# Recurrent attention and the first dense expert in one interleaved stage

**Profiler page.** How to read it: one execution, slowest core, us unless ns; L and a number is a source line. 1 busy time by engine, 2 the same in 40 slices (tenths; PEclk the granted TensorE clock), 3 DMA queues, 4 the chain that set the end, 5 groups by cost and what they waited for, 6 DMA issues and landing times.

```text
span 2528.1 us, 42727 instructions
## 1 busy us (share of the span) xinstructions
PE 2307.8 (91%) x17788; PEld 2137.5 (85%) x17788; DVE 1029.7 (41%) x1794; ACT 579.9 (23%) x927; POOL 107.5 (4%) x106
## 2 busy tenths in 40 slices
PE   3566768899899999999999999999999998699998
PEld 3466767888799989989989989989999988699998
DVE  6255553344432332332323323323233223666664
ACT  1011112211111111111111111111111122366664
POOL 0000000000000000000000000000000000122221
PEclk8566667799999999999999999999999999699999
DMA  6744445200000000000000000000000011556561
GB/s 183 195 98 94 94 107 122 75 26 25 1 26 1 25 26 1 26 2 25 25 1 26 26 1 25 11 16 26 1 1 1 1 38 38 205 209 242 199 227 58
DMA packets 151694, 159.74 MB, mean 63 GB/s; under 512 B 82620, under 2 KB 115040, under 8 KB 151538
## 3 DMA queue, kind: packets, MB, share of 16 engines
q1 hardware_dynamic: 146674, 145.14, 19.4%
q0 software_dynamic: 4864, 12.20, 1.3%
HBM read 130.56 MB, written 24.77 MB: 61 GB/s over the span
## 4 chain that ended last, share of the span: by engine, by line
PE 80%; DVE 9%; SPq 5%; DMA 3%; issue 2%; ACT 1%; POOL 0%; POOLq 0%; DVEq 0%; ACTq 0%
PE psG L1099 32%; PE psX L1114 16%; PE psG L1114 8%; PE psA L1114 8%; PE psG L1194 6%; PE psA L1207 6%; DVE sx L704 3%; DVE products L701 2%; SPq L335 1%; SPq L331 1%; SPq L312 1%; DMA r_scratch<-sr 1%; PE psG L1001 1%; PE psA L1001 1%; PE psX L1180 1%
## 5 line engine op out<-in xcount | busy, mean ns | idle before, releaser
L768 DVE SCALAR_TENSOR_TENSOR hl<-psG,hh 128x512 fp32r<-128x512 f32 x384 | 265.8, 693 | 1063.0 <-ACT hh L536 1062.6
L536 ACT ACTIVATE hh<-psG 128x512 fp32r<-128x512 f32 x384 | 230.0, 599 | 1373.8 <-PE psG L1099 1373.8
L1099 PE MATMUL psG<-xh,wl 128*128 128x512 f32 x1152 | 459.6, 399 | 0.0
L1099 PE MATMUL psG<-xl,wh 128*128 128x512 f32 x1152 | 458.4, 398 | 0.0
L1099 PE MATMUL psG<-xh,wh 128*128 128x512 f32 x1152 | 452.6, 393 | 2.3 <-issue 2.0
L1114 PE MATMUL psX<-wh,hh 128*128 128x384 f32 x768 | 261.5, 340 | 0.0
L1114 PE MATMUL psX<-wh,hl 128*128 128x384 f32 x768 | 260.1, 339 | 0.0
L1114 PE MATMUL psX<-wl,hh 128*128 128x384 f32 x768 | 258.4, 336 | 0.0
L1099 PEld LDWEIGHTS psG<-xh,wl 128*128 128x128 f32 x1152 | 218.0, 189 | 47.0
L1099 PEld LDWEIGHTS psG<-xh,wh 128*128 128x128 f32 x1152 | 218.4, 190 | 38.9 <-issue 3.6
L1099 PEld LDWEIGHTS psG<-xl,wh 128*128 128x128 f32 x1152 | 218.1, 189 | 37.0
(11 more groups left out here) (194 smaller groups left out, 3309.1 us busy)
## 6 DMA issues: line engine op xcount, KB each, us to landing
vs<-v_d SPq DMA_DIRECT2D x38, 768.0 KB, 6.3
vs<-v_d SPq DMA_DIRECT2D x19, 1536.0 KB, 12.1
ws<-w_d SPq DMA_DIRECT2D x32, 768.0 KB, 6.0
kT<-kT_d SPq DMA_DIRECT2D x48, 192.0 KB, 4.3
a_scratch<-an SPq DMA_DIRECT2D x12, 512.0 KB, 3.2
kall<-kn_d SPq DMA_DIRECT2D x3, 1536.0 KB, 12.0
qT<-qT_d SPq DMA_DIRECT2D x24, 192.0 KB, 5.0
kn<-kn_d SPq DMA_DIRECT2D x12, 384.0 KB, 5.6
```

The costliest lines, as they stand in the source:

```text
L536: act.activation(hh[kk % 3][:, :], ps_h[kk % (2 if last else 3)], ACT.Relu).then_inc(hh_ready, 1)
L768: dve.scalar_tensor_tensor(hl[b][:, :], ps_h[bank], 0.0, hh[b][:, :].bitcast(F32), ALU.max, ALU.subtract).then_inc(hl_ready, 1)
L1099: mm = pe.matmul(ps_h[kk % ahead], a[half][:, c, col], b[:, c, q], start=(n == 0), stop=(n == 3 * KC - 1))
```

**Starting point.**

| what | value |
| --- | --- |
| median of 3 runs | 2532.08 us (2530.15 to 2532.16) |
| span of the profiled execution | 2528.1 us |
| PE busy | 2307.8 us (91%) |
| PEld busy | 2137.5 us (85%) |
| DVE busy | 1029.7 us (41%) |
| ACT busy | 579.9 us (23%) |
| POOL busy | 107.5 us (4%) |
| mean granted TensorE clock | 0.920 |

**Task.**

```python
for t in range(S):                       # attention: a delta-rule recurrence
    y[:, :, t] = einsum('bhd,bhde->bhe', q[:, :, t], state)
    v_old = einsum('bhde,bhd->bhe', state, k_n[:, :, t])
    state = state + beta_t * einsum('bhd,bhe->bhde', k_n[:, :, t], v[:, :, t] - v_old)

P = exp(x @ w_gate - max)                # dense experts: Sinkhorn-balanced gates
for _ in range(8):
    P /= P.sum(1) + 1e-9;  P /= P.sum(0) + 1e-9;  P *= N / E
out = sum_e P[:, e] * (relu(x @ w1[e]) @ w2[e])

idx = argmax(normed(x) @ normed(emb).T / tau)    # routed experts: one per token
out[mask_e] = gate_w * (relu(x[mask_e] @ w1[e]) @ w2[e])
```

**Patch.** The attention and expert 0 become one unrolled loop over 104 steps. From step 8 on, each step has one dense block on TensorE: a hidden block of 128 features for 256 tokens (9 matmuls of 256 columns), and the second layer of the block two steps earlier (6 matmuls of 384 columns). The parts of the recurrence are placed at fixed steps, one chunk per 8 steps, and each chunk's 256 tokens are the dense unit that follows it. The attention's output is made token-major and transposed on TensorE in place of the DMAs; the gate scores are made per chunk. The products of keys and queries are made ahead for all chunks and kept in SBUF (`mt`), and masked by GpSimd. VectorE's solve runs 2 or 3 columns per step. Loads have one buffer where there were two. Expert 0's result goes to DRAM for 10 of 12 units and is loaded back, as SBUF has no room for it, and is scaled inside expert 1. The Sinkhorn steps begin after the last chunk, one half step per step, and the last five are in expert 1. The token order in `acc` changes, and x2 is stored by 24 DMAs in place of 6. Experts 1 to 7 and the routed stage keep their matmuls.

```diff
+LAG = 8
+NK = KF * NC
+LAST = NK + LAG
+AT_KS = [None, 4] + [10 + KF * (c - 2) for c in range(2, NC)]
+AT_X = [0, 6] + [t + 2 for t in AT_KS[2:]]
+AT_O = [0 + 1, 7] + [t + 3 for t in AT_KS[2:]]
+AT_W = [2, 8] + [t + 5 for t in AT_KS[2:]]
+AT_Y = [3, 9] + [t + 7 for t in AT_KS[2:]]
+AT_T = [t + 1 for t in AT_Y]
+AT_SC = [t + 1 for t in AT_T]
+UNIT = 2
+FILL = 4
+SOLVE_STEPS = [2, 2, 2, 2, 3, 2, 2, 2, 3, 2, 2, 2, 3, 2]
+AT_SOLVED = [None, 7] + [16 * n - 10 for n in range(2, NG)]
+SPILLED = 10
...
+                def block_hidden(k):
+                    u, f = divmod(k, KF)
...
+                    if k >= 2:
+                        pe.wait_ge(bl_ready, k - 1)
+                    for c in range(KC):
+                        for a, b in ((wh1, 0), (wh1, 1), (wl1, 0)):
+                            mm = pe.matmul(ps_b[k % 2], a[half][:, c, col], X[:, u, b, c, :], start=(n == 0), stop=(n == 3 * KC - 1))
+                            n += 1
+                    mm.then_inc(b1_done, 1)
...
+                def transpose_y(c):
+                    pe.wait_ge(y_ready, c + 1)
+                    rows = ysb[:, :, :].rearrange("p j d -> p (j d)")
+                    for i in range(ST):
+                        for k in range(KC):
+                            mm = pe.transpose(ps_xT[:, k, i * P:(i + 1) * P], rows[:, i * DM + k * P:i * DM + (k + 1) * P], ident)
+                    mm.then_inc(t_done, 1)
...
+                for s in range(LAST):
+                    k = block_of(s)
+                    if k is not None:
+                        block_hidden(k)
+                        if k >= UNIT:
+                            block_give(k - UNIT)
+                    if s in AT_KS:
+                        keys_state(AT_KS.index(s))
+                    if s in AT_T:
+                        transpose_y(AT_T.index(s))
+                    if s in AT_SC:
+                        scores(AT_SC.index(s))
+                    if s in AT_X:
+                        cross(AT_X.index(s))
+                    if s in AT_O:
+                        corner(AT_O.index(s))
+                    if s in AT_W:
+                        write_values(AT_W.index(s))
+                    if s in AT_Y:
+                        outputs(AT_Y.index(s))
+                    if 1 <= s < 8:
+                        pe.wait_ge(mt_copied, FILL + s)
+                        mix(FILL + s, psY)
+                        if s < 7:
+                            pe.wait_ge(an_ready, s + 5)
+                            gram(s + 5, psH)
...
+                for s in range(LAST):
+                    if s - 1 in AT_Y[0:NC - 1]:
+                        state(AT_Y.index(s - 1))
+                    u = unit_after(s)
+                    if u is not None:
+                        unit_out(u)
+                    k = block_of(s)
+                    if k is not None:
+                        low(k)
...
+                    if s in AT_KS:
+                        values(AT_KS.index(s))
...
+                    if s in SOLVE:
+                        solve(*SOLVE[s])
...
+                    if s >= first_iteration:
+                        sinkhorn_half(s - first_iteration)
```

More of the change, by code:

```diff
@@ L56, with solve_plan @@
 RT_EN, RT_SHIFTED, RT_ONEHOT = 7, 18, 22
+LAG = 8
[13 more added lines that the diff above has]
+SPILLED = 10
+def solve_plan():
+    plan, done = {}, 0
+    for s in range(8):
+        n = min(4, BS - 1 - done)
+        plan[s] = (1, done, done + n)
+        done += n
+    for n in range(2, NG):
+        done = 0
+        for i, k in enumerate(SOLVE_STEPS):
+            plan[AT_SOLVED[n] - len(SOLVE_STEPS) + 1 + i] = (n, done, done + k)
+            done += k
+    return plan
+SOLVE = solve_plan()
 def constants():
     p, q = np.arange(P)[:, None], np.arange(P)[None, :]
+    t = np.arange(NT)[None, :]
     made = {"ident": p == q, "before": p < q, "later": (p % C) < np.arange(C)[None, :],
@@ L98, in build @@
-        rs = [keep(f"rs{i}", [P, NJ, C]) for i in range(2)]
[L99 to L120, removed]
+        region = 4 * NT * DM
+        acc = keep("acc", [P, NT, DM])
+        ws1, ws2 = [None, None], [None, None]
@@ new lines, in build @@
+        for i in range(2):
+            ws1[i], ws2[i] = keep(f"ws1_{i}", [P, KC, FH]), keep(f"ws2_{i}", [P, FB, DM])
+        w_at = top[0]
+        wh1 = [keep(f"wh1_{i}", [P, KC, FH], F32R) for i in range(2)]
+        wh2 = [keep(f"wh2_{i}", [P, FB, DM], F32R) for i in range(2)]
+        wl_at = top[0]
+        wl1 = [keep(f"wl1_{i}", [P, KC, FH], F32R) for i in range(2)]
+        wl2 = [keep(f"wl2_{i}", [P, FB, DM], F32R) for i in range(2)]
+        h_at = top[0]
+        hh = [keep(f"hh{i}", [P, TG], F32R) for i in range(3)]
@@ new lines, in build @@
+        hl = [keep(f"hl{i}", [P, TG], F32R) for i in range(3)]
+        x_at = top[0]
+        X = keep("X", [P, NC, 2, KC, SLOT], F32R)
+        end_dense = top[0]
+        kq = [keep(f"kq{i}", [P, 2 * NJ, D], at=w_at + 4 * 2 * NJ * D * i) for i in range(KQ)]
+        fh1 = [keep(f"fh1_{i}", [P, KC, FH], at=wl_at + 4 * KC * FH * i) for i in range(2)]
+        fh2 = [keep(f"fh2_{i}", [P, FB, DM], at=wl_at + 8 * KC * FH + 4 * FB * DM * i) for i in range(2)]
+        hhA = [keep(f"hhA{i}", [P, SLOT], F32R, at=h_at + 4 * SLOT * i) for i in range(4)]
@@ new lines, in build @@
+        hlA = [keep(f"hlA{i}", [P, SLOT], F32R, at=h_at + 4 * SLOT * (4 + i)) for i in range(4)]
+        y0s = keep("y0s", [P, ST, DM], at=h_at + 4 * SLOT * 8)
+        an = [keep(f"an{i}", [P, NJ, C], at=h_at + 4 * SLOT * 4 * (1 + i)) for i in range(2)]
+        chunk_x, chunk_m = 4 * 2 * KC * SLOT, 4 * NJ * C
+        mt = [keep(f"mt{c}", [P, NJ, C], at=x_at + NC * (chunk_x - chunk_m) + c * chunk_m) for c in range(NC)]
+        pk = [keep(f"pk{i}", [P, NJ, C], at=x_at + chunk_x + i * chunk_m) for i in range(2)]
@@ new lines, in build @@
+        pq = [keep(f"pq{i}", [P, NJ, C], at=x_at + chunk_x + (2 + i) * chunk_m) for i in range(2)]
+        top[0] = base
+        kTs, qTs = keep("kT", [P, NJ, C]), keep("qT", [P, NJ, C])
+        kns, vns = keep("kn", [P, NJ, D]), keep("vn", [P, NJ, D])
+        rs = [keep(f"rs{i}", [P, NJ, C]) for i in range(2)]
+        ts, aos, xx = keep("ts", [P, NJ, BS]), keep("ao", [P, NJ, BS]), keep("xx", [P, NJ, BS])
+        zz, ww, st = keep("zz", [P, NJ, D]), keep("ww", [P, NJ, D]), keep("st", [P, NJ, D])
@@ L121, in build @@
+        ysb = keep("ysb", [P, NJ, D])
+        sa = [keep(f"sa{i}", [P, BS, BS]) for i in range(2)]
+        sx, sr = keep("sx", [P, BS, BS]), keep("sr", [P, BS, BS])
+        assert top[0] <= w_at
+        top[0] = small = end_dense
         cst = keep("cst", [P, sum(n for _, n in CONSTS)])
@@ L129, in build @@
         pr = keep("pr", [P, NT])
-        pq = keep("pq", [P, NT])
+        pq_ = keep("pq_", [P, NT])
         pc = keep("pc", [P, E])
@@ L140, in build @@
         nx = [keep(f"nx{i}", [P, NT]) for i in range(3)]
+        xf_at = top[0]
         x2T = [keep(f"x2T{i}", [P, KC, P]) for i in range(2)]
+        xf = keep("xf", [P, KC, SLOT], at=xf_at)
+        n0, n1, n2 = (keep(f"n{i}", [P, NC * NJ], at=xf_at + 4 * NC * NJ * i) for i in range(3))
         sq = keep("sq", [P, DM])
+        products = keep("products", [P, BS * BS // 4])
+        betas = keep("betas", [P, NC, NJ])
+        gam = keep("gam", [P, NC, NJ])
+        br = keep("br", [P, NC, NJ])
         assert top[0] <= nc.sbuf_usable_end
[L146 to L162, removed]
         top[0] = base + region
@@ L381, in _ @@
-                sp.wait_ge(y_ready, NC)
-                move_x(MOVED, NC)
-                sp.wait_ge(s_ready, NC)
-                load_half(0, 1)
-                with sp.Fori(1, E) as e:
+                load_parts(0)
+                halves(pk[0], kT, 0, s_pk[0])
+                sp.dma_start(betas[:, :, :], beta).then_inc(s_beta, 16)
+                halves(pk[1], kT, 1, s_pk[1])
+                halves(pq[0], qT, 0, s_pq[0])
+                halves(pq[1], qT, 1, s_pq[1])
+                for m in range(1, KQ):
+                    load_parts(m)
@@ new lines, in _ @@
+                sp.dma_start(embs[0:E, :], emb).then_inc(emb_in, 16)
+                sp.dma_start(cst[:, :], consts).then_inc(s_const, 16)
+                sp.dma_start(wgs[:, :, :], wg.rearrange("(k p) e -> p k e", p=P)).then_inc(s_wg, 16)
+                sp.dma_start(taus[:, :], tau.to_broadcast([P, 1])).then_inc(tau_in, 16)
+                sp.dma_start(vns[:, :, :], vn[0]).then_inc(s_vn, 16)
+                for c in range(2):
+                    store_a(c)
+                load_blocks(0)
@@ new lines, in _ @@
+                for m in range(KQ, PARTS):
+                    sp.wait_ge(s_red, m - KQ + 1)
+                    load_parts(m)
+                for c in range(2, 4):
+                    sp.wait_ge(m_done, c - 1)
+                    halves(pk[c % 2], kT, c, s_pk[c % 2])
+                    halves(pq[c % 2], qT, c, s_pq[c % 2])
+                for half in range(2):
```

(246 more changed lines are left out.)

693 lines of the change are left out of this document (371 added, 322 removed).

**Outcome.** The kernel now needs 4.6% less time.

| what | before | after |
| --- | --- | --- |
| median | 2531.11 us (4 runs, 2529.7 to 2532.16) | 2414.33 us (4 runs, 2411.43 to 2416.28) |
| ratio after / before | | 0.9539, 95% interval 0.9526 to 0.9553 |
| span of the profiled execution | 2528.1 us | 2413.8 us |
| PE busy | 2307.8 us (91%) | 2251.8 us (93%) |
| DVE / ACT / POOL busy | 1029.7 / 579.9 / 107.5 us | 1015.2 / 611.5 / 168.4 us |

The kernel is 117 us faster. The page's slices of the kernel after (60.3 us each) show where it changed: after two poor slices and a third at seven tenths, TensorE is full and at full clock from the fourth slice on, where it took until the ninth (of 63.2 us each) before.

What follows compares the result with a forecast made beforehand. TensorE, badly fed in the recurrence, and a serial tail bound the old head. New terms of 90, 75, 165, 200, 20 and 6 us make 556 against 692; with 8 us back, gain about 128: 2,404 us, range 2,350 to 2,455.

Steps and rivals of the forecast that it cites:

- badly fed: Recurrence until 441 us: TensorE busy 34.86 us of 50, clock near 0.61; this idle time was to go.
- a serial tail of moves, scores and splits: Old kernel after the recurrence, until 475 us: moves, separate score pass and split of x, all to go.
- The clock as the risk: Small matmuls hold dense blocks at clock 0.5, engine waits serial: about 2,740 us; chance of slower by over 0.2%: 0.04.
- The sum up to expert 1: Kernel start until the second expert is free to run: 556 us in place of 692.
- VectorE's first inverse: Start of the kernel: 90 us until the first inverse is back, much as before.
- The filling steps: After the first inverse: seven key/key and key/query products (3.7 us each) and the first chunks, 75 us.
- Chunks, blocks and their losses: After filling: ten chunks 165 us, dense blocks 200 us, Sinkhorn pace and the inverse's DMA chain 20 us for both.
- Handing over to the second expert: Between expert 0's dense blocks and the second expert: 6 us.
- about 27 us of solve per pair of chunks: Interleaved steps: VectorE's solve, against some 64 us of TensorE work per pair, doesn't bound the mix.
- the last twelve blocks: End of expert 0: VectorE sets the pace with Sinkhorn steps; 20 us together with the inverse's DMA chain.
- What is given back: Second expert carries five Sinkhorn halves and the scaling, the tail 24 smaller stores: 8 us back.

**Why the prediction was right.**

The forecast was 2404 us in 2350 to 2455 and faster; measured were 2414.33 us. The main cause of the 117 us is the overlap of the recurrence with expert 0's dense blocks: with these blocks put behind the recurrence again, and all else as changed, the kernel took 2519.4 us (one run), 105 us more.

**What bounds the old head.** The forecast said that TensorE is badly fed in the recurrence, by idle time and by a clock near 0.61, and that a serial tail of moves, scores and splits follows. Both parts are borne out: once dense blocks lie between the parts of the chunks, TensorE is busy 49.93 us of 50 at a granted clock of 1.00, where it had been busy 34.86 us of 50 at 0.61. Of 11.3 us saved per chunk over half is idle time filled, and most of the rest is the same small matmuls at a higher clock (64 of them in 2.00 us against 3.41 to 3.65 alone). That split is read from two traces, and was not tested by itself. The moves in the old tail are fewer than the description of the old kernel says: the trace shows 40 DMAs and not 80, of which 20 were issued after the last chunk, 442.4 to 455.8 us.

**The clock as the risk.** The strongest way to a slower kernel was that small matmuls, which had shown a granted clock of 0.72 with TensorE busy throughout (11.30 us of 11.30), would hold the dense blocks at half clock. They did not; the dense blocks lifted the small ones. The Trainium skill, "TensorE: Matmul & The Clock Gate", section "What's actually happening", says that the throttled state is the default and that activity releases it. The traces agree as far as they go: from 280 to 340 us, with the overlap taken back 0.64 and 44.74 us busy of 60, in the changed kernel 1.00 and 59.86 of 60. Why small matmuls alone had 0.72 while TensorE was never idle, no run here shows.

**The sum up to expert 1: 556 us forecast, 555.2 measured, but by errors that cancel.** That the two agree so well is luck. The recurrence cannot start before VectorE's first inverse is back from DRAM. This was forecast at 90 us, with the remark that it would be much as before; it had been 104.8 before and was 110.9 after. This is the term that was sized worst, by 21 us. About 10 us of it are VectorE waiting for GpSimd, which splits expert 0's weights at that time: with these four operations put behind the first solve the first inverse was back at 100.2 us and the kernel took 2401.7 us. The filling steps (the first eight, which have no dense block) were forecast at 75 us and took 65.7 (110.9 to 176.6). Chunks, blocks and their losses were forecast at 385 us and took 374.5 (176.6 to 551.1): a chunk adds 15.1 us to the 16.7 us of its eight blocks, where 16.5 had been put down (and 200 us for the blocks, which at 16.7 us for eight are 201). Handing over to the second expert was forecast at 6 us and took 4.1, two splits of its weights on VectorE.

**VectorE and the inverse's way through DRAM.** VectorE was said not to bound the interleaved steps, with about 27 us of solve per pair of chunks. The rows it names, 31 pairs of instructions at 342 and 382 ns, give 22.4 us; the conclusion is the same. It doesn't bound them: VectorE is busy 26 to 33 us of each 50 from 200 to 450 us, and no transfer of an inverse after the first kept TensorE waiting. In the filling steps it did cost time: two waits of TensorE, 5.8 and 5.7 us, ended with VectorE's work. In the last twelve blocks VectorE was to set the pace with the Sinkhorn steps. They cost some time, but it did not quite set the pace: from 516 to 551 us VectorE was busy 20.3 us of 35 and TensorE 31.48, at a granted clock of 0.90; TensorE's waits that ended with VectorE were 3.5 us.

**What is given back: 8 us forecast, 22 measured, and the reason was wrong.** The forecast charged the Sinkhorn halves and the scaling that moved into expert 1, and more stores at the end. Neither shows: TensorE waited for nothing between 556 and 760 us, and the stretch from the last hidden block to the end is 392.1 us against 392.8. What failed is that the sum gave experts 1 to 7, apart from those 8 us, their old cost. At each of the four turns of TensorE's loop over experts 2 to 6 it had 3.2 to 3.8 us without an instruction, 14.0 us in all, where the old kernel had 0.15 to 0.70 at five turns, 2.0 us in all. After three of the four the clock was then halved for 3 to 6 us. The experts in the loop took 207.4, 206.1 and 204.6 us against 201.4 to 201.9. With that loop written out the kernel took 2390.1 us, and experts 1 to 7 took 1442.5 us, as before the change (1444): the turns account for all of the 22 us. With 64 unneeded matmuls put at the start of the kernel, which only shift the loop in TensorE's instructions, it took 2393.8 us. Without the costly turns the kernel would have been 10 to 14 us below the forecast.

**Where the rest of the change's gain lies.** Token-major output, transposes on TensorE in place of the moves, and products made ahead brought expert 0's start forward by 24 us and expert 1's by 27 us with nothing overlapped, but that kernel as a whole was only 11 us faster than the old one (2519.4 against 2530.7), for it had costly loop turns too.

**What to carry to other kernels.**

Where a chain of small matmuls leaves the matrix engine idle and its clock low, independent dense work laid between its links costs less than its own time: here 43.1 us of chunk and blocks apart became 31.8 us together. Cost each stage at the clock and the busy share that it will have after the change, and look at the stages that the change leaves alone too, because a loop whose code merely lies elsewhere may cost more per turn. Work moved to GpSimd is not free for VectorE, even where GpSimd has time: here four of its operations at the wrong moment cost 12.6 us.

**What the runs showed of the hardware.**

**A turn of a long loop costs by where the loop lies.** On TensorE one turn cost 0.15 to 0.70 us of idle time in the old kernel, 3.2 to 3.8 us in the changed one, and 0.3 to 0.7 us again once 128 instructions (64 matmuls and their weight loads) were put ahead of it. The Trainium skill, "Runtime: NRT & Kernel Launch", section "Instruction fetch mechanics", says that a taken branch to a page outside the current window forces a DMA fetch before execution goes on. The trace agrees in kind: a 16 KB transfer of the instruction queue falls into each gap, and written out there is no gap. That the shift changes the cost is shown; that what counts is where the target of the jump lies in a page is our reading, and why it is 0.3 us in one place and 3.8 us in another was not measured further.

**A pause of about 3 us can cost more than itself, and not by its length alone.** After 3.77 us without a matmul the granted clock fell to 0.50, and nine matmuls took 4.20 us in place of 2.08; after 3.40 us in the same trace it stayed at 1.00 and they took 2.32. With the dense blocks put behind the recurrence it fell after 2.89 us and stayed at 1.00 after 3.41. After the gaps of 0.3 to 0.7 us in the shifted kernel it stayed at 1.00.

**GpSimd holds VectorE up whole instructions at a time.** While GpSimd subtracted 128x1536 arrays, 3.4 to 3.5 us each, VectorE's two-input operations on 128x160 took 2.2 to 3.4 us, and 0.33 us without it; a one-input operation (times one constant, plus another) took 3.3 and 0.24 us. The reciprocals in between took 1.15 us both times. The Trainium skill, "SBUF — State Buffer", section "Who interferes with whom", tells of a port pair that the two share as an exclusive lock, held for the whole instruction, and the trace agrees: between 59 and 76 us five of VectorE's instructions ended each within 0.2 us after one of GpSimd's.
